# The first product of the second part in 9 chunks of 512 tokens instead of 8 batches of 576

### What is the reference?

```python
# B, S, D, D_ff = 8, 576, 512, 1024
def _moe2_ref(x, w_in, conv_w, w_out):
    h = np.maximum(x @ w_in, 0.0)              # first product, ReLU
    hp = np.concatenate([zeros(B, 1, D_ff), h, zeros(B, 1, D_ff)], axis=1)
    for k in range(3):                         # along the tokens of one batch
        conv_out += conv_w[k][None, None, :] * hp[:, k:k + S, :]
    gate = 1.0 / (1.0 + np.exp(-conv_out))
    return h * gate @ w_out                    # second product
```

### Which lines change?

The second part's first product no longer follows the batches: the 4608 tokens are cut into 9 chunks of 512, and each `h_unit` makes 128 channels of one chunk with matmuls of 512 columns (`three`). A chunk c holds the end of batch c-1 and the start of batch c, with a zero column between them for the convolution (`gap`); ReLU, high half and low half are therefore made in two pieces where a chunk has two (`h_parts`, `hg_parts`). The convolution, the sigmoid and the gate take one row of up to 513 columns. Each of the eight channel tiles has its own row of ReLU output (`hp` with 8 rows instead of 2), and GpSimd carries its last two columns over to the next chunk and zeroes the new gap (`carry_edges`). x lies in DRAM as one row of all tokens. From chunk 2 on every chunk runs as four rounds of two `h_unit`s and one tile of the second product; in chunk 1 all `h_unit`s stand ahead of the rest of tile 2, and tile 3 moves into chunk 2. In batch 7 of the first part the fourth low half of g is made ahead of the low halves of the second part's first x.

```diff
@@ -90,9 +90,11 @@
                 return 20992 + f * 2 * T
             return (30208 if f < F2T // 2 else 0) + f % (F2T // 2) * 2 * T
 
-        def hg(h, par, f):
-            at = hg_at(h, f) + par * T
-            return split_arena[:, at:at + T]
+        def hg(h, c, f, columns):
+
+            token = c * BANK - 1 if columns.start == 1 else c * T
+            at = hg_at(h, f) + token % (2 * T)
+            return split_arena[:, at:at + columns.stop - columns.start]
...
-        xr2 = plain(UT_AT, DT, T)
-        xr2_first = plain(KN_AT, DT, T)
-        hp = plain(VG_AT, 2, T + 2)
-        cv = plain(VG_AT + 3 * F, 2, T)
-        gt = plain(1024, 2, T)
+        xr2 = plain(UT_AT, DT, BANK)
+        xr2_first = plain(KN_AT, DT, BANK)
+        NC = B * T // BANK
+        SHIFT = T - BANK
+        HPW = BANK + 4
+        HP_END = BANK + 3
+        HP_AT = KN_AT + DT * BANK
+        hp = plain(HP_AT, F2T, HPW)
+        cv = plain(HP_AT + F2T * HPW, 2, HPW)
+        gt = plain(1024, 2, HPW)
+        assert NC * BANK == B * T and NC == B + 1 and SHIFT * B == BANK
+        assert HP_AT + (F2T + 2) * HPW <= UT_AT and 1024 + 2 * HPW <= KT_AT
...
-        x1_dram = nc.dram_tensor("x1_dram", [B, D, T], F32, kind="Internal").ap()
+        x1_dram = nc.dram_tensor("x1_dram", [D, B * T], F32, kind="Internal").ap()
...
+        def gap(c):
+
+            return 2 + c * SHIFT
+
+        def h_parts(c):
+
+            return [p for p in (slice(2, gap(c)), slice(gap(c) + 1, HP_END)) if p.stop > p.start]
+
+        def hg_parts(c):
+
+            return [p for p in (slice(1, gap(c)), slice(gap(c) + 1, HP_END - 1)) if p.stop > p.start + 1]
+
+        def hg_range(c):
+            return hg_parts(c)[0].start, hg_parts(c)[-1].stop
+
+        def parts_to(u):
+
+            return sum(len(h_parts(c)) * min(F2T, u + 1 - c * F2T) for c in range(u // F2T + 1))
+
+        def tile_chunk(i):
+
+            return min((i + 1) // 4, NC - 1)
+
+        def first_of_chunk(i):
+            return i == 0 or tile_chunk(i) != tile_chunk(i - 1)
...
+                    e.wait_ge(s, 32 * (min(c, B - 1) + 1))
+                if c == 0:
                     e.wait_ge(kv_step, B * NJ)
-                elif b == 1:
+                elif c == 1:
                     e.wait_ge(g_lo, B * FT)
                 else:
-                    e.wait_ge(x2_lo, DT * b)
-                e.dma_start(x2_raw(b), x1_dram[b].rearrange("(a p) t -> p a t", p=P)).then_inc(x2_in, 16)
+                    e.wait_ge(x2_lo, DT * c)
+                e.dma_start(x2_raw(c), x1_dram[:, c * BANK:(c + 1) * BANK].rearrange("(a p) t -> p a t", p=P)).then_inc(x2_in, 16)
...
-            def h_unit(b, f):
-                if isinstance(b, int) and b == 0 and f < 2:
+            def h_unit(c, f):
+                u = c * F2T + f
+                if u < 2:
                     e.wait_ge(o_add, B * DT - 3 + f)
                 else:
-                    e.wait_ge(h_relu, b * F2T + f - 1)
+                    e.wait_ge(h_relu, parts_to(u - 2))
                 for d in range(DT):
                     if f == 0:
-                        if isinstance(b, int) and b == 0:
+                        if c == 0:
                             e.wait_ge(w2_lo, W2_OF[d] + 1)
-                        e.wait_ge(x2_lo, b * DT + d + 1)
-                    mm = both_halves(main_sets[f % 2], [w2in[h][:, d, f * P:(f + 1) * P] for h in (0, 1)],
-                                     [x2[h][:, d, :] for h in (0, 1)], d == 0, d == DT - 1)
+                        e.wait_ge(x2_lo, c * DT + d + 1)
+                    mm = three(main_sets[f % 2][:, 0, :], [w2in[h][:, d, f * P:(f + 1) * P] for h in (0, 1)],
+                               [x2[h][:, d, 0:BANK] for h in (0, 1)], d == 0, d == DT - 1)
                 mm.then_inc(h_done, 1)
...
-                    if t in (0, 4):
-                        e.wait_ge(hg_lo, (2 * k + t // 4) * F2T + f + 1)
+                    if first_of_chunk(i):
+                        e.wait_ge(hg_lo, parts_to(tile_chunk(i) * F2T + f))
                     if i == 0:
                         e.wait_ge(w2_lo, W2_OUT[f // 2] + 1)
-                    mm = three(y_banks[i % 4], [hg_rows(h, f, t) for h in (0, 1)],
+                    mm = three(y_banks[i % 4], [hg_rows(h, f, i % YT) for h in (0, 1)],
                                [w2out[h][:, f, :] for h in (0, 1)], f == 0, f == F2T - 1)
                 if fs[-1] == F2T - 1:
...
                     first_y(f - 4)
             h_unit(0, F2T - 1)
             first_y(3)
-            y_part(0, 2, [0, 1, 2, 3])
+            y_part(2, [0, 1, 2, 3])
             first_y(4)
-            y_part(0, 2, [4])
+            y_part(2, [4])
             first_y(5)
             h_unit(1, 0)
             for f in range(6, F2T):
                 first_y(f)
-            for f in range(1, 4):
+            for f in range(1, F2T):
                 h_unit(1, f)
-            y_part(0, 2, list(range(5, F2T)))
-            for f in range(4, F2T):
-                h_unit(1, f)
-            y_tile(0, 3)
-
-            def odd_batch(b):
+            y_part(2, list(range(5, F2T)))
+
+            for c in range(2, NC):
                 for t in range(4):
-                    h_unit(b, 2 * t)
-                    h_unit(b, 2 * t + 1)
-                    y_tile(b // 2, t)
-
-            def even_batch(b):
-                h_unit(b, 0)
-                for t in range(4, YT):
-                    y_tile(b // 2 - 1, t)
-                    for f in range(2 * t - 7, min(2 * t - 5, F2T)):
-                        h_unit(b, f)
-
-            for b in range(2, B):
-                if b % 2:
-                    odd_batch(b)
-                else:
-                    even_batch(b)
-            for t in range(4, YT):
-                y_tile(B // 2 - 1, t)
+                    h_unit(c, 2 * t)
+                    h_unit(c, 2 * t + 1)
+                    y_tile(4 * c - 5 + t)
+            for i in range(4 * NC - 5, 4 * NC):
+                y_tile(i)
...
-            def relu(b, f):
-                e.wait_ge(h_done, b * F2T + f + 1)
-                if f >= 2 or not (isinstance(b, int) and b == 0):
-                    e.wait_ge(hg_full, b * F2T + f - 1)
-                dst = hp[:, f % 2, 1:T + 1].rearrange("p (a b) -> p a b", a=2)
-                e.activation(dst, main_sets[f % 2][:, :, 0:NH], ACT.Relu).then_inc(h_relu, 1)
-
-            def sigmoid(b, f):
-                e.wait_ge(h_conv, b * F2T + f + 1)
-                if f >= 2 or not (isinstance(b, int) and b == 0):
-                    e.wait_ge(hg_lo, b * F2T + f - 1)
-                e.activation(gt[:, f % 2, :], cv[:, f % 2, :], ACT.Sigmoid).then_inc(h_gate, 1)
-
-            def hi_hg(b, par, f):
-                e.wait_ge(hg_full, b * F2T + f + 1)
-                if f == 0 and b >= 2:
-                    e.wait_ge(y_done, b // 2 * YT if b % 2 else (b // 2 - 1) * YT + 5)
-                e.activation(hg(0, par, f), gt[:, f % 2, :], ACT.Identity).then_inc(hg_hi, 1)
-
-            def tile_steps(b, par, f):
+            def relu(c, f):
+                e.wait_ge(h_done, c * F2T + f + 1)
+                if c > 0:
+                    e.wait_ge(edges_cut, (c - 1) * F2T + f + 1)
+                for p in h_parts(c):
+                    skip = 2 if p.start == 2 else 3
+                    e.activation(hp[:, f, p], main_sets[f % 2][:, 0, p.start - skip:p.stop - skip],
+                                 ACT.Relu).then_inc(h_relu, 1)
+
+            def sigmoid(c, f):
+                u = c * F2T + f
+                e.wait_ge(h_conv, u + 1)
+                if u >= 2:
+                    e.wait_ge(hg_lo, parts_to(u - 2))
+                a, b = hg_range(c)
+                e.activation(gt[:, f % 2, a:b], cv[:, f % 2, a:b], ACT.Sigmoid).then_inc(h_gate, 1)
+
+            def hi_hg(c, f):
+                e.wait_ge(hg_full, c * F2T + f + 1)
+                if f == 0 and c >= 2:
+                    e.wait_ge(y_done, 4 * c - 5)
+                for p in hg_parts(c):
+                    e.activation(hg(0, c, f, p), gt[:, f % 2, p], ACT.Identity).then_inc(hg_hi, 1)
+
+            def tile_steps(c, f):
 
                 if f < F2T:
-                    relu(b, f)
+                    relu(c, f)
                 if 1 <= f <= F2T:
-                    sigmoid(b, f - 1)
+                    sigmoid(c, f - 1)
                 if f >= 2:
-                    hi_hg(b, par, f - 2)
+                    hi_hg(c, f - 2)
...
-            def last_tiles(b):
-                if b < B - 1:
-                    hi_x2(b + 1)
+            def last_tiles(c):
+                if c < NC - 1:
+                    hi_x2(c + 1)
                 for f in range(F2T - 1, F2T + 2):
-                    tile_steps(b, b % 2, f)
-
-            def odd_batch(b):
-                for t in range(4):
-                    tile_steps(b, 1, 2 * t)
-                    if t < 3:
-                        tile_steps(b, 1, 2 * t + 1)
-                    else:
```

(216 more changed lines are left out.)

### Where does the old version spend its time?

How to read it: one execution, slowest core, us unless ns; L and a number is a source line. 1 busy time by engine, 2 the same in 40 slices (tenths; PEclk the granted TensorE clock), 3 DMA queues, 4 the chain that set the end, 5 groups by cost and what they waited for, 6 DMA issues and landing times.

```text
span 908.5 us, 15155 instructions
## 1 busy us (share of the span) xinstructions
PE 893.4 (98%) x6132; PEld 831.5 (92%) x6132; DVE 617.7 (68%) x952; ACT 398.8 (44%) x593; POOL 368.5 (41%) x233
## 2 busy tenths in 40 slices
PE   6999999999999999999999999999999999999998
PEld 5799899999999999999999999999999999898986
DVE  7787948678596685875656797767575666757550
ACT  6653554535444445355254354534343343434331
POOL 6673575364572643737132133232232222232220
PEclk9999999999999999999999999999999999999999
DMA  9736673565554645543332202200202020200001
GB/s 299 215 87 232 188 218 116 145 211 177 155 181 135 204 133 154 165 144 83 114 112 75 101 3 86 69 31 12 88 13 87 24 76 24 76 24 24 24 35 47
DMA packets 60037, 99.59 MB, mean 110 GB/s; under 512 B 6720, under 2 KB 25408, under 8 KB 58304
## 3 DMA queue, kind: packets, MB, share of 16 engines
q1 hardware_dynamic: 55360, 89.20, 32.0%
q10 hardware_dynamic: 4608, 9.44, 2.8%
HBM read 78.46 MB, written 19.11 MB: 107 GB/s over the span
## 4 chain that ended last, share of the span: by engine, by line
PE 91%; DVE 3%; POOL 3%; issue 2%; ACT 1%; DMA 0%; POOLq 0%; DVEq 0%; ACTq 0%
PE psum L549 55%; PE psum L541 30%; PE psum L628 2%; PE psum L715 2%; PE psum L665 1%; POOL plain_arena L1839 1%; POOL plain_arena L1821 1%; PE psum L587 1%; POOL plain_arena L1882 0%; DVE split_arena L1571 0%; DMA plain_arena<-in_kT 0%; DVE split_arena L1563 0%; DVE plain_arena L1322 0%; DVE plain_arena L1470 0%; DVE plain_arena L1371 0%
## 5 line engine op out<-in xcount | busy, mean ns | idle before, releaser
L549 PE MATMUL psum<-split_arena 128*128 128x288 f32 x4032 | 555.9, 296 | 1.2 <-DVE split_arena L1456 0.5
L549 PEld LDWEIGHTS psum<-split_arena 128*128 128x128 f32 x4032 | 545.2, 189 | 8.0 <-issue 1.6
L541 PE MATMUL psum<-split_arena 128*128 128x512 f32 x1248 | 294.3, 390 | 0.2 <-DVE split_arena L1456 0.2
L541 PEld LDWEIGHTS psum<-split_arena 128*128 128x128 f32 x1248 | 230.6, 188 | 46.7 <-DVE split_arena L1456 0.6
L1961 POOL TENSOR_TENSOR plain_arena<-plain_arena 128x576 f32<-128x576 f32 x64 | 107.7, 1683 | 279.2 <-ACT plain_arena L1081 279.2
L1592 DVE SCALAR_TENSOR_TENSOR plain_arena<-plain_arena 128x576 f32<-128x576 f32 x64 | 96.2, 1503 | 2.3
L1587 DVE TENSOR_SCALAR plain_arena<-plain_arena 128x576 f32<-128x576 f32 x64 | 36.0, 563 | 86.7 <-ACT plain_arena L1075 86.7
L1075 ACT ACTIVATE plain_arena<-psum 128x576 f32<-128x576 f32 x64 | 41.7, 651 | 106.6 <-PE psum L549 68.9
L1871 POOL TENSOR_TENSOR plain_arena<-plain_arena 128x2 f32<-128x2 f32 (+1 forms) x24 | 20.4, 852 | 126.6 <-DVE plain_arena L1487 126.6
L1882 POOL TENSOR_TENSOR plain_arena<-plain_arena 128x576 f32<-128x576 f32 x32 | 48.9, 1529 | 52.2 <-DVE plain_arena L1526 52.2
L1081 ACT ACTIVATE plain_arena<-plain_arena 128x576 f32<-128x576 f32 x64 | 43.7, 683 | 42.6 <-DVE split_arena L1765 39.5
(11 more groups left out here) (107 smaller groups left out, 780.9 us busy)
## 6 DMA issues: line engine op xcount, KB each, us to landing
x_dram<-plain_arena ACTq DMA_DIRECT2D x32, 288.0 KB, 2.1
plain_arena<-x_dram SPq DMA_DIRECT2D x8, 1152.0 KB, 6.2
out_rows<-plain_arena SPq DMA_DIRECT2D x36, 256.0 KB, 2.0
plain_arena<-in_kT SPq DMA_DIRECT2D x7, 1152.0 KB, 5.2
plain_arena<-in_k SPq DMA_DIRECT2D x7, 1024.0 KB, 7.0
plain_arena<-in_v SPq DMA_DIRECT2D x28, 256.0 KB, 4.2
plain_arena<-in_q_heads SPq DMA_DIRECT2D x6, 1152.0 KB, 8.2
split_arena<-q_max_dram SPq DMA_DIRECT2D x12, 576.0 KB, 6.4
```

The costliest lines, as they stand in the source:

```text
L541: mm = e.matmul(out, stat[s], mov[m], start=first and n == 0, stop=last and n == 2, skip_group_check=True)
L549: mm = e.matmul(out[:, h, 0:NH], stat[s], mov[m][:, h * NH:(h + 1) * NH], start=first and n == 0, stop=last and n == 2, skip_group_check=True)
```

### How long did it take before?

| | |
|---|---|
| median of 3 runs | 911.07 us (910.76 to 911.09) |
| profiled execution, its time | 910.3 us |
| profiled execution, its span | 908.5 us |
| TensorE matmul (PE) busy | 893.4 us, 98% |
| VectorE (DVE) busy | 617.7 us, 68% |
| ScalarE (ACT) busy | 398.8 us, 44% |
| GpSimd (POOL) busy | 368.5 us, 41% |
| chain that ended last | PE 91%, DVE 3%, POOL 3% |
| granted TensorE clock | 0.998 |

### What was expected?

TensorE was taken to bound the kernel where the change acts, with nothing but matmuls in the chain of waits behind 600 us. Sum: 911.1 - 7.6 + 4.0 + 0.8 - 0.4 = 907.9 us, range 905.0 to 910.4.

### Faster or slower?

The kernel needs nearly the same time, 0.22% less.

The changed kernel takes 908.38 us (median of 20 runs, 905.97 to 913.72), the kernel before 910.71 us (median of 20 runs, 909.31 to 912.46). The ratio is 0.9978, with a 95% interval from 0.9970 to 0.9985: faster by 0.2%, some 2 us. The profiled execution of the changed kernel took 905.97 us, the fastest of its twenty, with a span of 904.2 us, so it looks better than the kernel usually is.

A forecast was written before the change was run, and what follows sets the result against it.

The forecast's parts named there:

- What the change removes: Second part's first product: fewer, longer matmuls take 196.6 us of TensorE instead of 204.2, removing 7.6 us.
- What is given back at chunk 2: Chunk 2's start: TensorE gets ahead and waits for VectorE's x, giving back about 4 us.
- VectorE's cadence in chunk 1: Chunk 1's units: VectorE's time per unit falls from 3.63 us to about 3.3 us.
- Chunk 0: End of chunk 0: low halves as tight as in chunk 1 cost up to 1 us, 0.8 in the sum.
- The earlier low half of g: Making this low half of g earlier is worth 0 to 1 us, 0.4 us in the sum.
- The way to a slower kernel: Chunk 1: small instructions and edge copies stretch VectorE's cadence to 4.0 us, 5.6 us more, 913.5 us; slower by over 0.2%: 0.06.
- From chunk 2 on: Rounds hold 10.9 us of TensorE against some 7 us of VectorE, so edge copies and split pieces cost nothing.

The follow-up runs named there:

- the second profile: The changed kernel timed and profiled once more with nothing edited: 908.96 us, ratio 0.9981 to the kernel before.

### Why was the prediction right, and where its steps were not?

The forecast was 907.9 us, faster by some 3 us; 908.38 us was measured, faster by 0.2% (2.0 us by the ratio). The main cause is as forecast: fewer, longer matmuls save 8 to 9 us of TensorE, and a new wait of 3.92 us for VectorE gives about half of it back. The half clock behind the wait, which the forecast did not have, gives back another 2 to 3 us. A unit below is the first product's 128 channels of one chunk.

- **What the change removes.** The forecast was 7.6 us, from 1536 matmuls of 288 columns (0.133 us each) against 864 of 512 (0.2275 us each). The pace after is 0.2267 us, which makes it 204.3 - 195.9 = 8.4 us. The second product was taken as unchanged; its 36 tiles of 24 matmuls went from 5.46 us to 24 x 0.2267 = 5.44 us in these rows, which would be 0.7 us more, so the term was too small by 0.8 to 1.5 us. The mechanism is that a matmul costs 13 ns beyond its columns at 2.4 GHz, at each of the three lengths seen (256, 288 and 512), and 672 fewer are issued. With each long matmul cut into two of 256 columns, and all else kept, the kernel took 918.56 us instead of 908.96: the gain comes from the count.
- **What is given back at chunk 2.** The forecast was that TensorE, faster over the units of chunk 1 than VectorE, would wait about 4 us for VectorE's low halves of chunk 2's x. It is idle for 3.92 us there in both profiles of the changed kernel. With that x split one step earlier the kernel took 905.55 us against 908.96, 3.4 us less. This is the main reason why 8.4 us saved became 2. That 3.92 meets 4 so closely is in part luck: the forecast's 4 us was the delay of the whole first unit of chunk 2, while 3.92 us is the wait for the first of its four low halves. With the wait filled, at full clock, that unit started 4.1 us late and waited 0.59 us more inside, 4.7 us in all.
- **What the forecast missed: the clock behind the wait.** It counted the wait once. Behind 3.92 us without work TensorE's matmuls ran at a granted clock of 0.50 for some 3.4 us in one profile and 6 us in another, which cost 1.8 and 3.1 us of matmul time. With 16 matmuls that nobody reads put into the wait the clock stayed at 1.00 and the kernel took 907.42 us against 908.96, though the two intervals overlap. The different length of the slow stretch fits the wider spread of the changed kernel (905.97 to 913.72 us against 909.31 to 912.46), but it accounts for little more than 1 us of it, and no run separates the rest. The Trainium skill says in "TensorE: Matmul & The Clock Gate", section "What's actually happening", that the throttled state is the default and activity releases it. The windows agree: 0.50 behind the idle time, 1.00 again after several busy microseconds, and no fall where the engine was kept busy.
- **VectorE's cadence in chunk 1.** It was forecast to fall from 3.63 us (3.87 us in the next unit) to about 3.3 us a unit with the narrower tiles, and is 3.57 us. The first two instructions of the convolution shrank with the columns (0.51 to 0.48, 0.82 to 0.75 us). The low half, now two pieces, still takes 0.75 us, and the third instruction of the convolution, 1.64 to 1.87 us before, still takes 1.67 us, though it takes 0.75 us when GpSimd does not multiply beside it. The miss did little harm, as VectorE reached the x only about 24.1 us behind the start of chunk 1's second unit, against 23.5 in the forecast (566.52 us, less 545.1 us for that unit's end, plus its 2.7 us). By these 0.6 us the 4.7 us above exceed the forecast's 4.
- **Chunk 0.** 0.8 us were forecast at its end, for low halves as late as in chunk 1. The trace has 0.41 us (0.73 us in the second profile) at the start of the second product's first tile, where the first low half of the gated h is awaited: the size was about right, the place was not.
- **The earlier low half of g.** 0.4 us of gain were put into the sum for making the fourth low half of g, in the first part's last batch, ahead of the low halves of the second part's first x. With the old order put back the kernel took 909.03 us against 908.96: nothing that these runs can show.
- **The way to a slower kernel.** It was that GpSimd's edge copies and the split pieces stretch VectorE's cadence in chunk 1 to 4 us. The cadence was 3.57 us with both, and with the edge copies left out it stayed at 3.57 us and the time at 908.65 us.
- **From chunk 2 on.** It was forecast that the extra small instructions cost nothing there. In the profile after, TensorE runs from 600 to 901 us without a gap in the chain of waits.

The sum with what was measured: 8.4 to 9.1 us saved, less 3.9 us idle, less 1.8 us at half clock and 0.4 us in chunk 0, leave 2.3 to 3.0 us in one profile; with 3.1 and 0.7 us they leave 0.7 to 1.4 us in the other. From its first matmul to its last the second part takes 404.9 us before and 402.2 and 403.8 us in these two profiles, 2.7 and 1.1 us less, so the terms account for it. The measured interval is 1.4 to 2.7 us. The forecast gain was 3.2 us and came out 1.2 us too large. That it was no further off is luck: the missed half clock of 1.8 to 3.1 us and the 0.4 us for g were in part offset by a saving 0.8 to 1.5 us larger than forecast.

### What carries over to other kernels?

Where a product is issued in many short matmuls, count what each costs beyond its columns (13 ns here) and multiply it by the matmuls saved. Then look for the stage in which TensorE was only just held busy by another engine: making it faster there gives the gain back. Count a wait of some 4 us, as here, twice, once as idle time and once as the slower matmuls behind it, and look at the windows' granted clock, since busy time hides them. Waits up to 1.1 us cost no clock in these runs.

### What did the runs show of the hardware?

- A wait of 3.92 us let TensorE's clock fall from 2.4 to 1.2 GHz, and its matmuls then ran at half clock for some 3.4 us in one execution and 6 us in another with the same instructions. The clock fell in all five profiles with such a wait (3.15 to 3.92 us). Waits of 0.37, 0.53 and 1.12 us within 12 us left it at 1.00. With extra matmuls in the wait it stayed at 1.00, and the median time was lower (907.42 against 908.96 us).
- In chunk 1 the third convolution instruction takes 1.67 us on 513 columns when GpSimd is at its gate multiply, and 0.75 us alone. The timelines of both engines in the changed kernel:

```profile
563.85 1.52 POOL L1963 TENSOR_TENSOR plain_arena<-plain_arena 128x513 f32<-128x513 f32 x1 [1.28 <-ACT plain_arena L1103]
...
567.60 1.35 POOL L1963 TENSOR_TENSOR plain_arena<-plain_arena 128x513 f32<-128x513 f32 x1 [1.47 <-ACT plain_arena L1103]
```

```profile
564.27 1.65 DVE L1595 SCALAR_TENSOR_TENSOR plain_arena<-plain_arena 128x513 f32<-128x513 f32 x1
...
571.32 0.75 DVE L1595 SCALAR_TENSOR_TENSOR plain_arena<-plain_arena 128x513 f32<-128x513 f32 x1
```

  The long one lies beside the multiply that starts at 563.85 us, the short one behind the multiply that ends at 568.95 us. No run took the multiply away, so this cause is not shown. The Trainium skill, "SBUF — State Buffer", section "SBUF: two separate sides", says that the two engines share a pair of ports as an exclusive lock when VectorE has two SBUF inputs, and that the loser waits for the whole instruction. By that page the long one would be the wait for the multiply, and the two timelines agree with it.
